# Two early units of a fused attention and expert kernel: three-term products replaced by single-precision products

### Which function is being tuned?

```python
# q, k, v: (4, 8, 576, 64); chunks of 64 rows
scores = scale * q_c @ k_c^T ; attn = softmax(scores) ; x = attn @ v_c      # -> (2304, 512)
x = (x @ w_a) * (x @ w_b) @ w_out          # w_a, w_b: (512, 1536), w_out: (1536, 512)
p = probs / (probs.sum(-1) + 1e-9)         # four experts
out = sum over e of p[:, e] * (relu(x @ w1[e]) @ w2[e])   # w1: (512, 1024), w2: (1024, 512)
```

### What was edited?

The third and fourth units no longer use the parts HI and LO. Each block of 128 along the inner dimension is now one product of float32 operands, taken from the raw weights and from the saved float32 x (`single_product`): 8 products for the third unit, and 8 for the fourth, each of those as two products that write 64 partitions of the result (`SINGLE`). These units wait for the raw weights and for x instead of for the weights' LO parts. The load of the pair that reuses the raw buffer waits for the fourth unit too. The splits of these weights stay, for units 6 and 7.

```diff
+SINGLE = {2: 1, 3: 2}
...
                 for j in range(2, NPAIR):
                     sp.wait_ge(ab_lo, block_no(0, j - 1, 0))
+                    if j == 3:
+                        sp.wait_ge(unit_made, 8)
                     load_ab(j)
...
+            def single_product(p, m, kt):
+
+                at = m * 256 + kt % 2 * P
+                w = raw_block(1, kt // 2, p % 2)[:, at:at + P]
+                mov = xf_at(0, (F11, F12)[kt // 2])[:, kt % 2, :]
+                for c in range(0, P, P // SINGLE[p]):
+                    to = slice(c, c + P // SINGLE[p])
+                    last = pe.matmul(ps[to, UNIT_BANKS[p][m], 0:N], w[:, to], mov, start=kt == 0, stop=kt == 3,
+                                     skip_group_check=True)
+                return last
...
                 if 0 in halves:
-                    pe.wait_ge(ab_lo, base + 2)
+                    if p in SINGLE:
+                        pe.wait_ge(raw_in[1], 16)
+                        pe.wait_ge(raw_b_in[1], 16)
+                        pe.wait_ge(xf_set, 3)
+                    else:
+                        pe.wait_ge(ab_lo, base + 2)
...
                         for kt in rows:
+                            if p in SINGLE:
+                                last = single_product(p, m, kt)
+                                continue
                             stat, mov = operands(kt)
                             last = product(ps[:, banks[m], 0:N], stat, mov, kt == 0, kt == 3)
```

### What did one profiled run look like?

One profiled execution on the slowest core, in us unless ns is written; L12 is line 12 of the kernel. 1 busy time (PEld: TensorE's weight loads), 2 busy tenths in 40 slices (PEclk: granted clock), 3 DMA queues, 4 the chain that ended last, 5 costly groups with the idle time before them and its releaser, 6 DMA issues.

```text
span 1155.3 us, 18576 instructions
## 1 busy us (share of the span) xinstructions
PE 1150.5 (100%) x7475; PEld 1117.7 (97%) x7475; DVE 868.3 (75%) x1166; ACT 489.7 (42%) x830; POOL 0.7 (0%) x6
## 2 busy tenths in 40 slices
PE   9999999999999999999999999999999999999999
PEld 7999998889999999999999999999999999999999
DVE  7786889889788893367887878696346687777778
ACT  6554464444544542345434343334233533333334
POOL 0000000000000000000000000000000000000000
DMA  7396894979979989848777786857885867776762
GB/s 276 149 357 237 308 346 170 373 285 341 366 280 362 381 345 324 330 149 328 301 267 270 256 330 241 319 187 270 253 347 186 336 262 266 252 267 248 265 252 89
DMA packets 78201, 322.68 MB, mean 279 GB/s; under 512 B 8924, under 2 KB 19108, under 8 KB 61732
## 3 DMA queue, kind: packets, MB, share of 16 engines
q1 hardware_dynamic: 77396, 320.06, 75.1%
q10 hardware_dynamic: 720, 1.44, 0.3%
HBM read 221.81 MB, written 96.51 MB: 276 GB/s over the span
## 4 chain that ended last, share of the span: by engine, by line
PE 98%; DMA 1%; SPq 0%; issue 0%; DVE 0%
PE ps L738 22%; PE ps L739 22%; PE ps L740 22%; PE ps L1188 20%; PE ps L1099 11%; DMA late<-in_k 1%; PE ps L747 1%; PE ps L779 1%; PE ps L806 0%; SPq L431 0%; PE ps L878 0%; PE ps L755 0%; PE ps L766 0%; SPq L438 0%; SPq L450 0%
## 5 line engine op out<-in xcount | busy, mean ns | idle before, releaser
L1188 PE MATMUL ps<-hw,w2s 128*128 128x384 f32 x1320 | 231.4, 334 | 0.0
L1188 PEld LDWEIGHTS ps<-hw,w2s 128*128 128x128 f32 x1320 | 229.0, 188 | 0.0
L1317 ACT ACTIVATE ps<-ps 128x384 f32<-128x384 f32 (+1 forms) x185 | 92.1, 503 | 194.0 <-PE ps L740 184.1
L738 PE MATMUL ps<-x,wab 128*128 128x384 f32 x500 | 167.5, 335 | 0.0
L740 PE MATMUL ps<-x,wab 128*128 128x384 f32 x500 | 167.1, 334 | 0.0
L739 PE MATMUL ps<-x,wab 128*128 128x384 f32 x500 | 167.0, 334 | 0.0
L1317 ACT ACTIVATE hw<-xraw 128x768 fp32r<-128x768 f32 x112 | 94.6, 846 | 164.2 <-DVE xraw L2464 87.4
L738 PE MATMUL ps<-x,w1s 128*128 128x384 f32 x448 | 150.0, 335 | 0.0
L740 PE MATMUL ps<-x,w1s 128*128 128x384 f32 x448 | 149.6, 334 | 0.0
L739 PE MATMUL ps<-x,w1s 128*128 128x384 f32 x448 | 149.6, 334 | 0.0
L1099 PE MATMUL ps<-w,h 128*128 128x512 f32 x576 | 132.9, 391 | 0.0
(11 more groups left out here) (212 smaller groups left out, 1764.2 us busy)
## 6 DMA issues: line engine op xcount, KB each, us to landing
wab<-kept_ab SPq DMA_DIRECT2D x70, 512.0 KB, 5.5
w1s<-kept_w SPq DMA_DIRECT2D x32, 1024.0 KB, 6.7
w2s<-kept_w SPq DMA_DIRECT2D x16, 2048.0 KB, 7.6
w1s<-kept_w SPq DMA_DIRECT2D x16, 1536.0 KB, 6.2
w2s<-kept_w SPq DMA_DIRECT2D x16, 1536.0 KB, 6.5
kept_ab<-wab SPq DMA_DIRECT2D x42, 512.0 KB, 4.5
raw<-in_w SPq DMA_DIRECT2D x16, 1024.0 KB, 10.1
kept_w<-w SPq DMA_DIRECT2D x16, 1024.0 KB, 12.8
```

What stands on the lines that cost most here:

```text
L738: pe.matmul(dst, stat(HI), mov(HI), start=first, stop=False, skip_group_check=True)
L1188: return pe.matmul(ps[:, first_bank + s, 0:N], w2s[:, n, w_part, at:at + P], hw[:, H_PLACE[n], h_part, kt, :], start=begins, stop=ends, sk ...
L1317: return act.activation(dst, src, ACT.Copy)
```

### How fast was the old version?

| quantity | value |
|---|---|
| time, median of 3 runs | 1157.41 us (1157.38 to 1157.49) |
| profiled execution | 1157.11 us, span 1155.3 us |
| TensorE matmul (PE) busy | 1150.5 us, 100% of the span |
| TensorE weight load (PEld) busy | 1117.7 us, 97% |
| VectorE (DVE) busy | 868.3 us, 75% |
| ScalarE (ACT) busy | 489.7 us, 42% |
| chain that ended last | PE 98%, DMA 1% |
| granted TensorE clock | 1.0 of full speed |

### What was predicted before the run?

TensorE was taken to bound the kernel to the end; +1.1 us for each of two units plus some tenths for changes of matmul kind gave +2.3 to +3 us, so 1160.0 us, range 1156.0 to 1165.0.

### Faster or slower?

The kernel needs nearly the same time, 0.24% more.

The kernel takes 1160.36 us (1160.03 to 1161.58, 8 runs) where the kernel before takes 1157.45 us: a ratio of 1.0024, 95% interval 1.0015 to 1.0034, slower by 2.9 us. The profiled execution took 1160.34 us, its span is 1158.5 us. Of nine later executions of the change beside the experiments, eight took 1160.23 to 1161.75 us and one, the profiled one, 3880.87 us, with fp32r matmuls begun 0.63 us apart instead of 0.173 though the profile gives a clock of 1.0; it is a slow execution and stays out of every comparison.

The account below looks back on a forecast made before the run.

Parts of the forecast that it names:

- everything gained or lost on TensorE there reaches the end: Whole kernel: the chain of waits is 98% TensorE, so time gained or lost there arrives at the end almost undiminished.
- A single-precision product of 384 columns at 0.66 us: Third and fourth units: two instructions a product, estimated at 0.33 us each, against 0.52 us for three three-term matmuls.
- The other reading: Scores' two instructions overlap, product about 0.35 us: each unit gains 1.4 us, kernel 1154.7 us; faster by over 0.2%: chance 0.2.
- +1.1 us for the third unit: Third unit on TensorE: its 8 single-precision products take 5.3 us for 4.16.
- +1.1 us for the fourth unit with halves side by side: Fourth unit: 16 half products cost the same +1.1 us if column halves run side by side; otherwise +6.4 us.
- the sum of 2.3 to 3 us: Whole kernel: both units' +1.1 us plus some tenths for changes between kinds of matmul, +2.3 to +3 us.
- the later load of raw weights costs nothing: Raw weights' load moves from 30 us to about 42 us; contents wanted only after the third pair is split; no cost.

### Why was the prediction right?

**The main cause of the 2.9 us is TensorE's own time in the two changed units.** From the transposes ahead of the third unit to the thirteenth product of the fifth, TensorE took 14.46 us before and 16.85 us after, 2.39 us more. It has no later wait in the trace after, so the difference travels on: the same work stands 2.50 us later at 177 us and 2.52 us later at 1138 us, 0.10 us of which were there ahead of the two units.

**That everything gained or lost on TensorE there reaches the end: held in the traces of before and after.** TensorE was busy for 100% of the span in both. It is no law of this kernel, though: with the third unit alone changed, TensorE lost 0.8 us in these two units and the kernel took 1160.9 us on one chip and 1164.1 us on another, 3.4 and 6.5 us over the kernel before. The traces of its executions of 1163.6 and 1164.9 us show where most of that arose: TensorE idle for 1.9 and 2.3 us amid attention scores near 676 us, 1.8 us more lost in each behind that at a lower clock, and 0.8 and 1.7 us of waiting for VectorE between 170 and 450 us.

**A single-precision product of 384 columns at 0.66 us, read from attention scores of 64 columns: measured 0.67 us.** The first four products of the third unit, eight instructions, took 2.68 us. The step that carried it was to count what starts together: 16 products of scores in 0.51 us look cheap until one sees that four tiles share the time. The other reading, in which the two instructions of a product overlap and a product takes 0.35 us, would have made the kernel faster; the 0.335 us of each instruction rule it out. The Trainium skill, page FP8 and Floating Point Precision, section TensorE Precision Notes, says that true FP32 takes four passes through the array; the trace agrees, 0.67 us being 3.9 times the 0.173 us of one fp32r matmul. If each fp32r matmul is one pass, which the page does not say, an estimate from the page alone is a third more for four passes in place of three; 0.67 us in place of 0.52 to 0.57 us is 18 to 29% more.

**+1.1 us for the third unit: mis-sized, it measured +0.8 us** with that unit alone changed (0.83 and 0.78 us in two traces). The forecast took the three-term matmuls at 0.173 us each, as they run in a full unit. Half a unit between transposes and scores, 12 matmuls, took 2.29 us, 0.19 us each, so there was less to lose.

**+1.1 us for the fourth unit with halves side by side: mis-sized the other way, +1.6 us** (2.39 less 0.8). With whole products in the fourth unit the two units took 0.60 us less, so the whole products cost about +1.0 us and the cutting itself 0.6 us, where groups of halves begin and end. That the halves run side by side held: two weight loads every 0.33 us, and a loss of 1.35 us when the left halves were all put ahead of the right ones. The two errors, -0.3 and +0.5 us, nearly cancel. That the sum of 2.3 to 3 us held, and the time came within 0.4 us of the forecast, is in that measure luck; the sign and the mechanism are not.

**That the later load of raw weights costs nothing: held on TensorE in these units, not settled for the time.** With that wait alone added to the kernel before, the two units took 14.47 us as before, and TensorE waited for nothing between 40 and 170 us. The time was 1158.43 for 1157.58 us, a ratio of 1.0007 (0.9998 to 1.0017), which excludes neither nothing nor some tenths of a microsecond.

**What stays open.** Of the 2.9 us, 2.5 are TensorE's. The rest, 0.4 us of the medians, is not settled: in the two profiled executions it lies behind the issue of the last stores (2.52 us later, with a span 3.2 us longer), but one pair of executions does not tell a cause from chance. Half settled is why TensorE waited amid the attention scores near 676 us with the third unit alone changed and with whole products in the fourth unit, and not in the change. In all three traces with that wait a piece of instructions was being loaded by DMA when TensorE stopped inside a tile, where the kernel has no wait, and it went on 1.40 to 1.46 us after the piece had landed; in the change the piece came 3.95 us ahead of these scores. The wait is in the kernels with fewer matmuls than the kernel before (7467 and 7459 for 7475) and in no other; the change has exactly as many as the kernel before. No run moved the instructions alone, so this is read from traces and not shown by experiment.

### What carries over to other kernels?

Where TensorE is busy throughout, price a change of data type by the start of the instruction that follows the group, and take the price from instructions of the same type elsewhere in the trace, after counting how many run at once. Three fp32r matmuls beat one single-precision product here, 0.52 to 0.57 us against 0.67 us. Cutting the columns in halves gains nothing on TensorE, for a half takes as long as the whole; here it cost 0.6 us. It also kept the number of matmuls as it was before, and the kernel with whole products took 1163.6 us, 3.2 us longer than with halves, with waits far behind that the trace of the change does not have. Judge a small change by the stretch it touches as well as by the time: what TensorE took in the two units repeated within 0.03 us, while the time of one kernel moved by 3 us with such waits. Where TensorE idles and the profile names no releaser, look at the DMA queue of instructions.

### What did the runs show of the hardware?

A TensorE instruction on one column half began while three earlier ones on the other half had yet to start. This was seen when the fourth unit issued eight instructions on the left half of the columns and then eight on the right: the right's first began at 33.77 us, with the left's fifth, and from there to the left's end loads and matmuls ran doubled. The Trainium skill, page TensorE: Matmul & The Clock Gate, section The mechanism, says that weight loads are pulled ahead and that matmuls start and end in program order. The counts here (two, then four, then two under way) don't fit that for matmuls on different column tiles, and the time doesn't either: the two changed units took 1.35 us longer than with alternating halves, and not about 4.

A short idle time can cost about as much again in clock. With the third unit alone changed, TensorE idled for 1.88 us before the scores at 676.51 us; the granted clock was still 1.00 up to 677 us, 0.80 in the next microsecond and 0.50, the lower of its two levels (1.2 for 2.4 GHz), from 678 to 681 us, with matmuls begun 0.32 us apart instead of 0.173; from 682 us on it was 1.00 again. The windows of that run (stretch, width, busy time of PE, PEld, DVE, ACT and POOL, then the clock, the DMA share and GB/s):

```profile
670.00:674.00 4.00, 4.00 (x100) 3.75 (x102) 1.49 (x2) 1.79 (x3) 0.00 (x0) 1.00 0.92 341
674.00:678.00 4.00, 2.12 (x65) 1.92 (x58) 0.93 (x2) 1.21 (x4) 0.00 (x0) 0.95 0.99 416
678.00:682.00 4.00, 4.00 (x16) 4.00 (x16) 1.74 (x3) 1.05 (x3) 0.00 (x0) 0.62 0.66 279
```

The last row counts 16 matmuls in 4 us; the kernel before has 25 there. In the chain of waits of that run, the same two long groups of products lie on either side of the wait:

```profile
656.19 14.56 PE ps L1210 x84
691.22 14.56 PE ps L1210 x84
```

They stand 35.03 us apart, and 31.35 us in the kernel before (653.86 and 685.21 us): 3.68 us lost, 1.88 of them idle and 1.8 at the lower clock. In the other trace of this kernel an idle time of 2.30 us cost 4.12 us in all, 1.8 of them at the lower clock. With whole products in the fourth unit an idle time of 1.54 us at the same place cost 1.76 us in all, and the clock stayed at 1.00.

Instructions come by DMA too, in 59 pieces a run here. Three traces show TensorE stopping while such a piece was under way and going on 1.40 to 1.46 us after it had landed, 1.5 to 2.3 us idle in all. That it had run out of instructions is a reading of these traces; no run tested it.
